# The second pair's q projections, moved from one attention head to the next

**Trace summary.** The page is one execution under the profiler, slowest core; times in us unless marked ns, Lnnn a source line. Parts: engine busy times, 40 slices in busy tenths (PEclk is TensorE's granted clock), DMA queues, the critical chain, the costliest instruction groups (busy, mean ns, idle before and its releaser), DMA issues.

```text
span 933.6 us, 16925 instructions
## 1 busy us (share of the span) xinstructions
PE 878.3 (94%) x5229; PEld 741.7 (79%) x5229; DVE 477.8 (51%) x1245; ACT 449.7 (48%) x1154; POOL 232.7 (25%) x305
## 2 busy tenths in 40 slices
PE   7998998999989999999999999999999899999987
PEld 4777777777777788888888888888999787888965
DVE  6787887888878643221131113111334657465564
ACT  4787777777777433211111112111133667676665
POOL 3534536354433100000000000000002628163421
PEclk9999999999999999999999999999999899999999
DMA  8655555565411232300000000000001111212122
GB/s 198 159 129 153 151 136 147 129 157 141 114 44 32 91 113 90 91 1 1 1 0 1 1 1 1 0 1 1 1 1 26 26 40 40 84 44 72 32 72 68
DMA packets 94384, 60.42 MB, mean 65 GB/s; under 512 B 68214, under 2 KB 76636, under 8 KB 94332
## 3 DMA queue, kind: packets, MB, share of 16 engines
q1 hardware_dynamic: 93132, 59.44, 23.8%
q10 hardware_dynamic: 1200, 0.30, 0.1%
HBM read 41.24 MB, written 4.91 MB: 49 GB/s over the span
## 4 chain that ended last, share of the span: by engine, by line
PE 86%; issue 7%; DVE 4%; ACT 3%; DVEq 0%; ACTq 0%
PE slot L925 11%; PE slot L926 11%; PE slot L927 11%; PE ptp L969 9%; PE ptp L925 7%; PE ptp L926 7%; PE ptp L927 7%; PE O L999 6%; PE slot L949 5%; PE slot L950 4%; PE slot L1058 2%; PE ptp L983 1%; PE slot L953 1%; PE slot L1095 1%; PE slot L1063 1%
## 5 line engine op out<-in xcount | busy, mean ns | idle before, releaser
L1466 ACT ACTIVATE hhi<-ptp 128x512 fp32r<-128x512 f32 (+1 forms) x80 | 44.4, 555 | 317.4 <-PE ptp L927 317.4
L1793 DVE SCALAR_TENSOR_TENSOR hlo<-ptp,hhi 128x512 fp32r<-128x512 f32 (+1 forms) x80 | 51.0, 638 | 277.4 <-ACT hhi L1466 277.4
L1296 ACT ACTIVATE Pb<-biased,row_min 64x576 f32<-64x576 f32 (+4 forms) x240 | 144.9, 604 | 78.6 <-DVE row_min L1581 76.7
L969 PE MATMUL ptp<-identf,Pb 128*128 128x128 f32 (+1 forms) x720 | 113.4, 266 | 33.2 <-issue 31.2
L1592 DVE TENSOR_TENSOR PTlo<-ptp,PThi 128x320 fp32r<-128x320 f32 (+4 forms) x240 | 116.3, 485 | 21.0 <-ACT PThi L1309 15.9
L925 PE MATMUL slot<-hhi,w2hi 128*128 128x512 f32 (+1 forms) x320 | 117.8, 368 | 0.3 <-DVE hlo L1793 0.3
L927 PE MATMUL slot<-hhi,w2lo 128*128 128x512 f32 (+1 forms) x320 | 117.7, 368 | 0.0
L927 PE MATMUL ptp<-uhi,w1lo 128*128 128x512 f32 (+1 forms) x320 | 117.7, 368 | 0.0
L925 PE MATMUL ptp<-uhi,w1hi 128*128 128x512 f32 (+1 forms) x320 | 117.7, 368 | 0.0
L926 PE MATMUL ptp<-ulo,w1hi 128*128 128x512 f32 (+1 forms) x320 | 117.7, 368 | 0.0
L926 PE MATMUL slot<-hlo,w2hi 128*128 128x512 f32 (+1 forms) x320 | 117.7, 368 | 0.0
(11 more groups left out here) (186 smaller groups left out, 1766.7 us busy)
## 6 DMA issues: line engine op xcount, KB each, us to landing
KX<-QK SPq DMA_DIRECT2D x46, 288.0 KB, 3.8
ncum<-neg_cum SPq DMA_DIRECT2D x32, 288.0 KB, 3.8
norm<-factors SPq DMA_DIRECT2D x46, 144.0 KB, 3.1
qkn<-in_q SPq DMA_DIRECT2D x32, 128.0 KB, 3.1
vn<-in_v SPq DMA_DIRECT2D x32, 128.0 KB, 2.9
w1raw<-in_moe_w_ch SPq DMA_DIRECT2D x16, 256.0 KB, 2.8
w2raw<-in_moe_w_ch SPq DMA_DIRECT2D x16, 256.0 KB, 3.1
out<-osb SPq DMA_DIRECT2D x16, 256.0 KB, 2.1
```

Of the source, the lines that this page charges most:

```text
L969: last = pe.transpose(ptp[n % 2][:, j * w:(j + 1) * w], Pb[i][0:w, j * P:(j + 1) * P], identf[0:w, 0:w])
L1296: act.activation(Pb[i][0:w, 0:n], biased[0:w, m % 2, 0:n], ACT.Exp, bias=row_min[0:w, m % 10:m % 10 + 1], scale=-1.0, accum_out=row_sum[u] ...
L1793: dve.scalar_tensor_tensor(out=hlo[f % 2][:, 0:n], in0=hidden_bank(c, f), scalar=0.0, in1=hhi[f % 2][:, 0:n], op0=ALU.max, op1=ALU.subtrac ...
```

**Starting point.**

| | us |
|---|---|
| median of 3 runs | 940.49 (938.48 to 942.21) |
| the profiled execution, time | 935.41 |
| its span | 933.6 |
| TensorE busy | 878.3 (94%) |
| VectorE busy | 477.8 (51%) |
| ScalarE busy | 449.7 (48%) |
| GpSimd busy | 232.7 (25%) |
| chain that ended last: TensorE, issue, VectorE, ScalarE | 86%, 7%, 4%, 3% |

**Reference program.**

```python
def _moe2_ref(x, w_gate, wq, wk, wv, wo):
    logits = x @ w_gate
    ...
    for e in range(E):                      # E = 4 experts, head width 64
        q = x @ wq[e]
        k = x @ wk[e]
        v = x @ wv[e]
        scores = scale * (q @ k.transpose(0, 2, 1))
        scores = np.where(causal, -1000000000.0, scores)
        scores = scores - scores.max(-1, keepdims=True)
        a = np.exp(scores)
        a /= a.sum(-1, keepdims=True) + 1e-09
        ye = a @ v @ wo[e]
        ...                                 # added, weighted by the top-2 gate
```

**Patch.** The two q units of pair 1, `Q[1][0]` and `Q[1][1]`, leave head a, where they stood behind its third and fourth tiles, and stand in head b behind its first and second tiles. Head a keeps the two k units. GpSimd's program keeps its order, and the count that it waits for follows the q unit.

```diff
-        SEQ_C = [a[0], K[1][0], a[1], K[1][1], a[2], Q[1][0], a[3], Q[1][1], a[4]] + b
+        SEQ_C = [a[0], K[1][0], a[1], K[1][1], a[2], a[3], a[4]]
+        SEQ_C += [b[0], Q[1][0], b[1], Q[1][1], b[2], b[3], b[4]]
         SEQ_C += [c[0], K[0][0], c[1], K[0][1], c[2], OUT[0], c[3], OUT[1], OUT[2], c[4]]
         SEQ_C += [d_[0], V[0], Q[0][0], d_[1], Q[0][1], V[1], d_[2], OUT[3], V[2], d_[3], V[3], OUT[4], d_[4], V[4]]
```

**Outcome.** Slower: a run takes 2.2% more time than it did.

| | before | after |
|---|---|---|
| median of four runs, us | 939.50 (938.48 to 942.21) | 960.19 (957.49 to 961.94) |
| the profiled execution, us | 935.41 | 961.43 |
| its span, us | 933.6 | 959.6 |
| TensorE busy, us | 878.3 | 889.6 |
| VectorE busy, us | 477.8 | 478.3 |

The ratio is 1.0218, with an interval of 1.0185 to 1.0252: 20.7 us slower. The range of the prediction ended at 954.

A forecast was written before the change was run, and what follows sets the result against it. TensorE was taken as the limit where the change acts, with GpSimd's split nearly without slack. Losses of 4 + 4 + 1 - 1 = 8 us, plus 1 us for clock, gave 949.0 us, range 944.0 to 954.0.

The forecast's parts named there:

- the chain and its direction: Second batch: GpSimd's 9.55 us split, released by the second q unit, ends just before TensorE's next k unit; moving it means slower, chance 0.84.
- the gate's hold on VectorE: In GpSimd's split chain: the gate's sum holds VectorE too, but ends earlier and adds nothing.
- step 1: Head b: two q units of about 1.6 us fill TensorE's gaps of 0.58, 0.32 and 0.44 us, gaining about 1.3 us per batch.
- the barer head a: Head a, without the q units: perhaps 0.4 us of new TensorE gaps.
- the prediction's 782.5 us: Second batch: forecast time when the moved second q unit ends, behind head b's second tile; GpSimd's split then starts near 782.8.
- the last batch: Last batch: it has no split for a next batch and only gains, 1 us.
- step 2: First batch: GpSimd began its copies without waiting, being late anyway, so the loss was put at only 1 us.
- step 3: Whole kernel: 1 us lost to a lower granted clock after longer stalls.
- The two middle batches: Second and third batches: the k unit starts 4.0 us later in each, gaps already counted.

**Why the direction was right and the size was wrong.**

**Main cause of the outcome.** GpSimd may overwrite the batch's split input only when the second q unit has read it, and TensorE's next k unit, the first projection of the next batch, needs the new split. With the q units moved one head later (from head a to head b), the 9.5 us of the split no longer fit into TensorE's work up to that k unit, and TensorE waits in each of the first three batches. Shown from two sides: with the order of units untouched and only the split's start put off by as much, the kernel took 959.69 us against 960.19 us for the change; with the split left out, the two orders took 940.46 and 943.69 us. So about 17.5 of the 20.7 us need the split, and about 3.2 us are the order itself. The two sides need not add up: the late split alone cost about 20 us, with a single long wait of 4.05 us where the change has several shorter ones.

**Right: the chain and its direction.** The prediction read from the traces that the split takes 9.55 us and ended only 0.5 us before the k unit, and forecast a slower kernel. In the second batch after the change GpSimd began at 789.45 us, ended at 798.94 us, and the k unit began at 798.99 us.

**Right: that the gate's hold on VectorE adds nothing.** VectorE did wait 2.44 us for the gate's sum and TensorE 2.60 us after that. But with the gate's sums put ahead of the split that wait was gone and, where the clock held, the k unit came only 1.5 us earlier, by what the split's chain had shrunk; the kernel took 956.97 us.

**Wrong step 1: the gain by fuller gaps, 1.3 us per batch, less 0.4 us for the barer head a.** The gaps of 0.58, 0.32 and 0.44 us did close: head b now runs without a wait up to the transposes of its third tile. But the gaps moved and grew. Before, head b had waits of 0.58, 0.32, 0.44, 0.27 and 0.41 us, 2.0 us in all. After, head a has 0.68 and 1.43 us, and head b still has 0.79 and 1.12 us on its bare tiles: 4.0 us. The new gaps in head a had been put at 0.4 us and measured 2.1. The reason given for the gaps was incomplete too. It named the scores, the minimum and the exponential of a tile; but for the wait of 1.43 us the exponential had ended at 780.5 us, and the transposes began at 782.93, 0.10 us after VectorE had read the PSUM tile that they overwrite. VectorE had worked almost without a break from 779.41 us on, 0.92 us of it on the second k unit, which head a keeps. So the q unit ended 16.66 us after the batch's first scores, where the prediction's 782.5 us stands for 15.2, and the k unit came 5.08 us late in a middle batch and not 4.0. With the split left out and the clock full in both, the changed order took 49.03 us from k unit to k unit where the old one took 47.32 us, and the last batch, forecast to gain 1 us, lost 1.35 us up to its last products (45.23 to 46.58).

**Wrong step 2: 1 us for the first batch.** It lost 4.1 us. The prediction reasoned that GpSimd was late there anyway. It was, but the q unit now came later still: GpSimd waited 2.34 us and the k unit came 1.2 us later, after 22.62 us in place of 21.41. The rest of the loss, 2.9 us, lies behind the k unit (28.86 us in place of 25.94). The kernel before had its low clock ahead of the k unit in this batch (0.84): TensorE reached the k unit at 741.34 us, after the split had ended at 740.06. The kernel after has it behind the k unit (0.89). TensorE was busy for 42.9 us in both, so the 4.1 us are waiting and not a lower clock.

**Wrong step 3, the largest: 1 us for the lower clock, in all.** In the second batch TensorE's granted clock read 1.00 until about 797.6 us, the end of its wait of 2.60 us, and from there 0.50, which is 1.2 in place of 2.4 GHz, until about 804.4 us. The part of the batch behind the k unit took 34.92 us in place of 32.32: 2.6 us per middle batch, 5.2 us in the two, where the sum had 1. That it is idleness that costs the clock was shown by filling the wait with 20 matmuls without use: behind the k unit the clock then read 1.00 and the stretch took 32.44 us. The Trainium skill, "TensorE: Matmul & The Clock Gate", Part 1, describes these two levels and a gate that follows how busy the array has lately been; the traces agree, with 0.50 behind the wait and 1.00 where it was filled.

**The corrected sum.** The two middle batches lost 5.1 us each up to the k unit (forecast 4) and 5.2 us together behind it (forecast 1 in all), the first batch 4.1 us (forecast 1), and the last 1.35 us up to its last products (forecast a gain of 1): 20.9 us where the sum had 9, against 20.7 us between the medians. That the two agree so closely is partly luck, since single runs of one kernel differ by about 4 us. Of the 20.9 us about 5.4 are TensorE busy for longer, the clock, and 15.5 are TensorE idle. The profiles themselves are 26.0 us apart: 1.1 us lie ahead of the stage, and the last stretch took 13.59 us at clock 0.96 before and 17.67 us at 0.69 after. That stretch is not the change's: with the order of before and no split it took 18.10 us at 0.69, and with the changed order and no split 13.66 us at 0.96.

**Open.** What decides, run by run, where the clock falls was not settled. With the wait filled, the kernel took 949.92 us in one run and 956.95 to 959.61 us in the other three, and its trace shows low-clock stretches in head a and in the last batch that the changed kernel did not have there. The same page and part calls the slow matmuls at a kernel's start "run-variable"; that is another place, but the end stretch here varied in the same way, at 0.96 or 0.69 without regard to the order.

**What to carry to other kernels.**

Before a unit that reads a buffer is moved later, find who waits to overwrite that buffer and how much of the time from its last reader to its next reader is slack: here 9.5 us of GpSimd's work stood in a span of 10.3 us from the end of the last reader to the start of the next, and the move brought the last reader's end 5.6 us later in the batch. Units taken from a stretch without gaps to fill gaps elsewhere may open larger gaps where they stood: here the tiles left bare in head a ran at the pace of VectorE, which had to read the PSUM tile of two transposes earlier before TensorE could overwrite it. And a wait of TensorE of some microseconds should be priced with the slower clock behind it, here half as much again in the middle batches (5.1 and 2.6 us); where the kernel before already ran at the low clock nearby, as in the first batch, the low stretch only changed its place.

**What the runs showed that was not expected.**

- Waits in a row, with work between them, did what a single long one would: waits of 0.79, 1.12 and 2.60 us that ended at 791.2, 793.8 and 797.7 us were followed by a clock of 0.50 for about 7 us, and with the late split one wait of 4.05 us brought the same level while TensorE still waited. In the kernel before, the first batch had waits of 0.88, 0.61, 0.44 and 0.41 us that ended between 731.3 and 734.5 us, and a clock of 0.50 from 736 to 740 us.
- 20 matmuls without use, 2.80 us in all, kept the granted clock behind the k unit at 1.00 in place of 0.50, at no cost to the k unit's start in the third batch (26.53 and 26.50 us after the first scores), and yet the median of the kernel gained only about 2 us, within the spread of its runs.
